# First weights folded by row parity, and chunks of x loaded in one transfer of 96 rows

**Trace summary.** The page is one execution under the profiler, slowest core; times in us unless marked ns, Lnnn a source line. Parts: engine busy times, 40 slices in busy tenths (PEclk is TensorE's granted clock), DMA queues, the critical chain, the costliest instruction groups (busy, mean ns, idle before and its releaser), DMA issues.

```text
span 1005.3 us, 16115 instructions
## 1 busy us (share of the span) xinstructions
PE 997.5 (99%) x6022; PEld 879.1 (87%) x6022; DVE 623.6 (62%) x1099; ACT 614.1 (61%) x1112; POOL 266.5 (27%) x204
## 2 busy tenths in 40 slices
PE   9999999999999999999999999999999999999998
PEld 4677888888898898888888889889889888989998
DVE  1888666666656666665666666665666666566532
ACT  4778666556656656655655655665665665565554
POOL 1123553222222222222222222222222222223220
PEclk9999999999999999999999999999999999999999
DMA  8883110100200100200100010010020010010000
GB/s 230 259 248 110 58 43 7 53 1 6 53 1 7 53 2 6 53 1 1 40 20 1 6 54 1 6 53 2 6 53 1 6 54 1 1 27 1 1 22 17
DMA packets 25260, 39.27 MB, mean 39 GB/s; under 512 B 3439, under 2 KB 16634, under 8 KB 25182
## 3 DMA queue, kind: packets, MB, share of 16 engines
q1 hardware_dynamic: 25182, 38.25, 13.3%
HBM read 25.76 MB, written 12.47 MB: 38 GB/s over the span
## 4 chain that ended last, share of the span: by engine, by line
PE 96%; DVE 1%; DMA 1%; ACT 1%; issue 0%; SPq 0%; ACTq 0%; DVEq 0%
PE p_h L464 25%; PE p_y2a L464 14%; PE p_y2b L464 14%; PE p_eo L464 13%; PE p_y1a L464 13%; PE p_y1b L464 13%; PE p_se L464 1%; PE p_so L464 1%; DVE h L949 1%; DMA alternating_sums<-m_row 1%; DMA x_raw<-x 0%; DMA stage_scratch<-wraw 0%; DVE g_lo L888 0%; DVE e_full L924 0%; DVE h L895 0%
## 5 line engine op out<-in xcount | busy, mean ns | idle before, releaser
L426 POOL TENSOR_TENSOR g_lo<-g,g_hi 128x512 fp32r<-128x512 f32 x176 | 228.6, 1299 | 623.9 <-DVE g_lo L888 621.1
L771 ACT ACTIVATE g<-p_h 128x512 f32<-128x512 f32 (+1 forms) x184 | 109.6, 596 | 329.7 <-PE p_h L464 329.7
L924 DVE SCALAR_TENSOR_TENSOR e_full<-xm,w1m,p_eo 128x256 f32<-128x256 f32 x183 | 87.8, 480 | 314.9 <-PE p_eo L464 314.8
L949 DVE SCALAR_TENSOR_TENSOR h<-a,h 128x512 f32<-128x512 f32 (+1 forms) x192 | 236.6, 1232 | 0.3 <-ACT a L763 0.3
L464 PE MATMUL p_h<-y_hi,wi_hi 128*128 128x512 f32 (+1 forms) x368 | 144.3, 392 | 0.8 <-ACT y_hi L786 0.8
L464 PE MATMUL p_h<-y_hi,wi_lo 128*128 128x512 f32 (+1 forms) x368 | 144.0, 391 | 0.0
L464 PE MATMUL p_h<-y_lo,wi_hi 128*128 128x512 f32 (+1 forms) x368 | 142.2, 392 | 0.0
L757 ACT ACTIVATE a<-h,half 128x512 f32<-128x512 f32 (+1 forms) x192 | 136.9, 713 | 3.1 <-DVE h L895 3.1
L888 DVE TENSOR_TENSOR g_lo<-h,g_hi 128x512 fp32r<-128x512 f32 (+1 forms) x192 | 132.8, 692 | 6.0 <-ACT g_hi L749 4.4
L778 ACT CAST g_hi<-g 128x512 fp32r<-128x512 f32 (+1 forms) x192 | 117.6, 612 | 5.4
L763 ACT ACTIVATE a<-a 128x512 f32<-128x512 f32 (+1 forms) x192 | 119.1, 620 | 0.0
(11 more groups left out here) (126 smaller groups left out, 2058.1 us busy)
## 6 DMA issues: line engine op xcount, KB each, us to landing
z<-stage_scratch SPq DMA_DIRECT2D x24, 256.0 KB, 3.6
out<-y_out SPq DMA_DIRECT2D x42, 128.0 KB, 2.3
x_raw<-x SPq DMA_DIRECT2D x16, 256.0 KB, 5.2
tw<-twid SPq DMA_DIRECT2D x24, 128.0 KB, 3.5
stage_scratch<-s SPq DMA_DIRECT2D x8, 384.0 KB, 3.9
wi_raw<-w_in SPq DMA_DIRECT2D x4, 512.0 KB, 8.1
wo_raw<-w_out SPq DMA_DIRECT2D x4, 512.0 KB, 6.8
wraw<-w_in SPq DMA_DIRECT2D x4, 512.0 KB, 4.7
```

The lines of the kernel that those rows point to most:

```text
L426: nc.gpsimd.tensor_tensor(g2_lo[l2 % 2][:, 0:w], g2[l2 % 2][:, 0:w], f32(g2_hi[l2 % 2][:, 0:w]), ALU.subtract).then_inc(g2_lo_done, 1)
L771: nc.scalar.activation(g2[n2 % 2][:, 0:w], h2_bank(n2)[:, 0:w], ACT.Prelu, alpha=0.01).then_inc(g2_done, 1)
L924: nc.vector.scalar_tensor_tensor(e_full[n % 2][:], xm[:], w1m[:, f:f + 1], eo_bank(n)[:, 0:PAIRS], ALU.mult, ALU.add).then_inc(e_done, 1)
L949: nc.vector.scalar_tensor_tensor(h1[m % 4][:, 0:w], a1[m % 2][:, 0:w], 1.0, h1[m % 4][:, 0:w], ALU.min, ALU.max).then_inc(g1_done, 1)
```

**Timings so far.**

- median of three runs: 1006.83 us
- profiled execution: time, span: 1007.11 us, 1005.3 us
- TensorE products busy: 997.5 us (99%)
- VectorE busy: 623.6 us (62%)
- ScalarE busy: 614.1 us (61%)
- GpSimd busy: 266.5 us (27%)
- chain that ended last, TensorE's share: 96%
- granted TensorE clock: 1.0

**Computes.**

```python
X = np.fft.fft(x, axis=1)          # x: 2 x 3008 x 256, float32
X = np.fft.fft(X, axis=2)
x = X.real.reshape(6016, 256)
h = x @ moe_w_in                   # 256 x 2048
g = np.where(h >= 1, h, np.where(h <= -1, 0.0, (h + 1) ** 2 / 4))
x = g @ moe_w_out                  # 2048 x 256
h = x @ moe2_w_in
return np.maximum(0.01 * h, h) @ moe2_w_out
```

**Change tried.** The cosines of one row of the weights' transform over columns k and 128 - k differ only by a sign, set by the parity of the row; with sines it is the same. Rows are therefore loaded in pairs (an even and an odd one on a partition), and one product of each parity with a matrix of 128 columns (cosines of 0 to 64, sines of 1 to 63, laid out as the code shows) gives all that the combinations need. The combinations themselves are left out of the weights: the products are copied from PSUM into `wi_raw` as they are, and the z of stage 2 is combined instead, by sums and differences of its columns c, c + 128, 128 - c and 256 - c (VectorE makes `ab` and the sums, GpSimd the differences, ScalarE the edge columns). All four quarters are folded ahead of stage 2. The `hi` parts are now made by VectorE and the `lo` parts by GpSimd, both from `wi_raw`. A chunk of x is one transfer; the first batch's brings 96 rows, and the padding begins at row 96. Of seven warm-up products five are left. The transfers of the sums stand elsewhere in SyncE's order.

```diff
-CW = 2 * P + 1
-XCUT = 64
-WARM = 7
+CW = P + 1
+PAD = 96
+WARM = 5
...
-FOLD_SLOT = {1: (2, 0), 2: (2, 1), 4: (3, 0), 6: (3, 1)}
+FOLD_SLOT = {1: 2, 3: 3}
...
-        p_fold = [[p_se, p_so], [p_eo, p_h2]]
-        odd_mask = c_raw[:, 0, 2 * P:CW]
+        p_fold = [[p_se, p_so], [p_eo, p_h2], p_y1, p_y2]
+        odd_mask = c_raw[:, 0, P:CW]
...
-            def load_x_top(c):
+            def load_x(c):
                 bt, i, b = c // NCH, c % NCH, c % NCH
+                rows = PAD if bt == 0 else NB
                 if bt == 1:
                     sp.wait_ge(st1_done, i + 1)
-                sp.dma_start(x_raw[b][0:XCUT, :, :], x_v[bt * NB:bt * NB + XCUT,
-                                                         i * CH:(i + 1) * CH, :]).then_inc(x_in[b], 16)
-
-            def load_x_rest(c):
-                bt, i, b = c // NCH, c % NCH, c % NCH
-                if bt == 0:
-                    sp.wait_ge(x_pad[b % 2], b // 2 + 1)
-                sp.dma_start(x_raw[b][XCUT:NB, :, :], x_v[bt * NB + XCUT:(bt + 1) * NB,
-                                                          i * CH:(i + 1) * CH, :]).then_inc(x_in[b], 16)
-
-            def load_x(c):
-                load_x_top(c)
-                load_x_rest(c)
+                sp.dma_start(x_raw[b][0:rows, :, :],
+                             x_v[bt * NB:bt * NB + rows, i * CH:(i + 1) * CH, :]).then_inc(x_in[b], 16)
...
-                sp.dma_start(wi_raw[:, :, t * 512:(t + 1) * 512], in_dram(w_in1, t)).then_inc(wi_in[t], 16)
+                sp.dma_start(wi_raw[:, :, t * 512:(t + 1) * 512],
+                             w_in1.rearrange("(p k) f -> p k f", p=P)[:, :, t * 512:(t + 1) * 512]).then_inc(wi_in[t], 16)
...
-            load_x_top(0)
             for c in range(NCH):
-                if c + 1 < NCH:
-                    load_x_top(c + 1)
-                load_x_rest(c)
-            sp.dma_start(c_raw[:], coltf.rearrange("(k p) c -> p k c", p=P)).then_inc(c_in, 16)
+                load_x(c)
+            sp.dma_start(c_raw[:], coltf.rearrange("(p k) c -> p k c", p=P)).then_inc(c_in, 16)
             load_wi(0)
             for q in range(2):
                 load_tw(q, q)
@@ -304,22 +298,24 @@
             load_wi(2)
             for c in range(NCH):
                 store_first(c)
+            load_wi(3)
+            store_m(0)
             sp.wait_ge(first_out, 16 * NCH)
             for q in range(2):
                 load_z(q, q, 0)
-            store_m(0)
+            store_m(1)
             store_stage1(0)
             store_stage1(1)
             load_m(0)
+            load_m(1)
             load_wo(0)
-            store_m(1)
             store_stage1(2)
-            load_wi(3)
-            load_m(1)
+            store_m(2)
             load_x(NCH)
             store_stage1(3)
             load_x(NCH + 1)
             store_stage1(4)
+            load_m(2)
             load_wo(1)
...
+            def fold_low(t):
+                pool.wait_ge(fold_hi, t + 1)
+                for kind, hi, lo in ((0, w1e_hi, w1e_lo), (1, w1o_hi, w1o_lo)):
+                    last = nc.gpsimd.tensor_tensor(part(lo, t), part(wi_raw[:, kind, :], t), f32(part(hi, t)),
+                                                   ALU.subtract)
+                last.then_inc(fold_lo, 1)
+
+            def z_minus(m, q, tile):
+                pool.wait_ge(z_sum, m + 1)
+                if tile > 0:
+                    pool.wait_ge(st2_done, m - 1)
+                out4 = zf[q][:].rearrange("p g (h c) -> p g h c", h=2)
+                nc.gpsimd.tensor_tensor(out4[:, :, ::-1, R1 + 1:P], ab[q][:, :, :, 1:R1], ab[q][:, :, :, P - 1:R1:-1],
+                                        ALU.subtract).then_inc(z_diff, 1)
+
+            fold_low(0)
+            for q in range(2):
+                z_minus(q, q, 0)
+            fold_low(1)
...
+                if c < NCH:
+                    pe.wait_ge(x_pad[c % 2], c // 2 + 1)
+                pe.wait_ge(x_in[c % NCH], 16 * (c // NCH) + 16)
                 if c >= NCH:
                     pe.wait_ge(s1_copied, c)
+                    pe.wait_ge(fold_raw, QUARTERS)
...
-            def fold_w(t, kind):
-                if t == 0 and kind == 0:
+            def fold_w(t):
+                if t == 0:
                     pe.wait_ge(c_in, 16)
-                if kind == 0:
-                    pe.wait_ge(wi_in[t], 16)
-                if t == 2 and kind == 0:
-                    pe.wait_ge(x1_lo_done, 1)
-                    pe.wait_ge(xm_in, 16)
-                elif t == 3:
-                    pe.wait_ge(fold_lo, 5 + kind)
-                cols = slice(kind * P, (kind + 1) * P)
+                pe.wait_ge(wi_in[t], 16)
+                if t > 1:
+                    pe.wait_ge(s1_copied, NCH + t - 3)
                 for k in range(2):
-                    last = mm(p_fold[t == 1][kind][:], c_raw[:, k, cols], wi_raw[:, k, t * 512:(t + 1) * 512],
-                              start=(k == 0), stop=(k == 1))
-                last.then_inc(fold_done, 1)
+                    mm(p_fold[t][k][:], c_raw[:, k, 0:P], wi_raw[:, k, t * 512:(t + 1) * 512], start=True,
+                       stop=True).then_inc(fold_done, 1)
...
-            for t in range(2):
-                for kind in range(2):
-                    fold_w(t, kind)
+            for t in range(QUARTERS):
+                fold_w(t)
...
+                pe.wait_ge(z_diff, m + 1)
                 pe.wait_ge(z_edge, m + 1)
                 if q == 0 and not first:
                     pe.wait_ge(x1_hi_done, 2 * tile)
                     pe.wait_ge(x1_lo_done, 2 * tile)
                     if tile == 1:
-                        pe.wait_ge(fold_lo, 2 * QUARTERS)
                         pe.wait_ge(xm_in, 16)
                     else:
                         pe.wait_ge(r_done, tile - 1)
                 elif q == 0:
-                    pe.wait_ge(fold_lo, 2)
+                    pe.wait_ge(fold_raw, 1)
...
-                        pe.wait_ge(fold_lo, max(f // 2 + 2, 4))
+                        pe.wait_ge(fold_lo, f // 4 + 1)
+                    if g == 0:
+                        pe.wait_ge(fold_raw, 2)
...
-                    if g in FOLD_SLOT:
-                        fold_w(*FOLD_SLOT[g])
...
-                act.wait_ge(z_in[q], 16 * (tile + 1))
+                act.wait_ge(z_sum, m + 1)
                 if not (tile == 0):
                     act.wait_ge(st2_done, m - 1)
-                nc.scalar.copy(zf[q][:, :, 0:D:P], z[q][:, :, 0:D:P]).then_inc(z_edge, 1)
+                nc.scalar.copy(zf[q][:, :, 0:P:R1], ab[q][:, :, :, 0])
+                nc.scalar.copy(zf[q][:, :, P:D:R1], ab[q][:, :, ::-1, R1]).then_inc(z_edge, 1)
...
-            def fold_out(t, kind):
-                act.wait_ge(fold_done, 2 * t + kind + 1)
-                if kind == 0:
-                    nc.scalar.copy(quarter(w1e_hi, t), folded(t, 0)).then_inc(fold_hi, 1)
-                else:
-                    nc.scalar.mul(quarter(w1o_hi, t), folded(t, 1), odd_mask).then_inc(fold_hi, 1)
-                    if t > 1:
-                        act.wait_ge(m_out[t % 2], 16 * (t // 2))
-                    nc.scalar.copy(m_row[:, t % 2, :], p_fold[t == 1][1][0:1, :]).then_inc(m_done, 1)
+            def fold_out(t):
+                act.wait_ge(fold_done, 2 * t + 1)
+                even, odd = quarter(wi_raw[:, 0, :], t), quarter(wi_raw[:, 1, :], t)
+                nc.scalar.copy(even[0:R1], folded(t, 0)[0:R1])
+                if t > 1:
+                    act.wait_ge(m_out[t - 2], 16)
+                nc.scalar.copy(m_row[R1:R1 + 1, t % 2, :], p_fold[t][0][R1:R1 + 1, :]).then_inc(m_done, 1)
+                act.wait_ge(fold_done, 2 * t + 2)
+                nc.scalar.mul(odd[R1:P], folded(t, 0)[R1:P], odd_mask[R1:P])
+                nc.scalar.copy(odd[0:R1], folded(t, 1)[0:R1])
+                nc.scalar.copy(even[R1:P], folded(t, 1)[R1:P]).then_inc(fold_raw, 1)
 
             for c in range(NCH):
                 copy_stage1(c)
-            fold_out(0, 0)
-            fold_out(0, 1)
-            fold_out(1, 0)
+            for t in range(3):
+                fold_out(t)
...
+            fold_out(3)
...
-                nc.vector.memset(x_raw[b][R1:P, :, :], 0.0).then_inc(x_pad[0], 1)
+                nc.vector.memset(x_raw[b][PAD:P, :, :], 0.0).then_inc(x_pad[0], 1)
...
-                nc.vector.tensor_tensor(zf[q][:, :, 1:P], z[q][:, :, 1:P], z[q][:, :, D - 1:P:-1], ALU.add)
-                nc.vector.tensor_tensor(zf[q][:, :, P + 1:D], z[q][:, :, 1:P], z[q][:, :, D - 1:P:-1],
-                                        ALU.subtract).then_inc(z_fold, 1)
-
-            def fold_out(t, kind):
-                dve.wait_ge(fold_hi, 2 * t + kind + 1)
-                if kind == 0:
-                    nc.vector.tensor_tensor(quarter(w1e_lo, t), folded(t, 0), f32(quarter(w1e_hi, t)),
-                                            ALU.subtract).then_inc(fold_lo, 1)
-                else:
```

(112 more changed lines are left out.)

**Effect.** The kernel now needs 3.8% more time.

The changed kernel takes 1044.99 us, the median of four runs (1044.39 to 1047.06), beside 1007.11 us before: a ratio of 1.0377 (95% interval 1.0357 to 1.0398). It is 38 us slower, where 1003.0 was forecast.

A forecast was written before the change was run, and what follows sets the result against it. TensorE was taken to set the pace where the change acts. The terms -2 - 3.4 + 0.7 + 1 were summed to about -3.8 us, giving 1003.0 us, range 999.8 to 1006.5.

The forecast's parts named there:

- an earlier chunk of x: First tile's slots: one round trip of the sums less ahead of the load frees quarter 2's folding, 2 us won.
- folding that leaves the slots of the first tile: First tile's slots: quarter 3's two folding pieces leave TensorE's chain of waits, 3.4 us won.
- 0.7 us lost ahead of stage 2: Prologue: ScalarE's five copies a quarter move stage 2 from 28.3 to about 29, eating the start's gain and 0.7 us more.
- 1 us lost to GpSimd: First slots: busy VectorE shares them with 3 us of GpSimd subtraction a quarter, so TensorE waits for VectorE, 1 us lost.
- The start: Prologue: two warm-up products of about 0.8 us each and an earlier first x give about 1 us.
- The way to slower that the prediction named: Stage 2 of each of eleven tiles waits some 0.6 us for z's halves, about 1010 us; slower had chance 0.08.

**Why the prediction was wrong.**

It forecast 1003.0 us and put 0.08 on slower; the kernel took 1044.99 beside 1007.11. Its sum was 2 us won by an earlier chunk of x, 3.4 us by folding that leaves the slots of the first tile, 0.7 us lost ahead of stage 2 and 1 us lost to GpSimd. That is 3.7 us won, not the 3.8 it states; the tenth changes nothing.

**The main cause: chunks of 94 rows.** The changed kernel loads each chunk of the second batch by one transfer of 94 rows, where there were two of 64 and 30. While nothing else moved, the rate was 51 to 53 GB/s at a share of 0.13 of the sixteen transfer engines, which is two of them. With the two transfers put back, and nothing else, the changed kernel took 1014.26 us, 30.7 less; with the one transfer alone, the kernel before went from 1007.25 to 1047.82. The count matters, not the size or the number of pieces: 90 and 4 rows took 1013.82 us, and 47 and 47 took 1102.51, with a share of 0.06, one engine. 96, 64 and 90 have large divisors up to 16 (16, 16 and 15), 94 has 2 and 47 has 1. The Trainium skill says this in "DMA: Bandwidth & Descriptors", section "Why a DMA increments its semaphore by 16 and not by 1": a transfer issued by SyncE runs on the largest number of engines up to 16 that divides the slowest dimension on both sides. The traces agree, with 0.13 for 94 rows and 0.06 for 47; the 15 engines of 90 rows are borne out only by the time.

**How two engines stop the whole first tile.** At 53 GB/s a chunk of 376 KB takes 7 us of both engines, and eight of them are to come in the first tile. Transfers issued behind them land late: loads of `wo_raw` took 13.0 us at the median where they took 6.8, and a store of stage 1 took 14.6. That fits a share of each later transfer that waits on these two engines, but the profile doesn't say which engines a transfer used. SyncE itself is held too: issuing one store took it 7.60 us where it had taken 0.40. TensorE did 172 products between 31 and 94 us where it had done 290; it was busy 42.1 of the 63 us instead of 61.4, with the clock down to 0.81 on average behind the waits.

**The step that failed.** The prediction said that the second batch's first chunk comes 2 us earlier, because one round trip of the sums less stands ahead of its load, and it put the step from two transfers to one at nothing; that step was worth 30.7 of the 37.9 us lost. It read the order of SyncE's program but not the row count on that path: the code takes 96 rows for the first batch and 94 for the second. The chunk was issued at 29.4 instead of 33.2 us, and its products ran at 40.75 instead of 37.92. The 2 us are not there with the two transfers put back either: the products then ran at 38.00 us. They no longer waited for the chunk; stage 2 had started 1.65 us later, and where the third quarter's folding had stood TensorE waited 0.8 and 0.9 us for VectorE's sums.

**GpSimd's subtractions, priced at 1 us, cost 3.6 to 4.6.** The prediction named this loss, waits for VectorE in the first slots, but put it at 1 us without working it out. In the trace VectorE's operations stand still while GpSimd subtracts: two operations on two SBUF operands took 1.77 us where they take 0.69 alone, and a cast 1.50 for 0.41, each beside one of the new subtractions. Without the subtractions of the last two quarters (and with 64 and 30 rows) the kernel took 1009.71 instead of 1014.26 us at the median, 1007.18 instead of 1010.8 between single runs at full clock, and TensorE's waits for VectorE's `g_lo` (the low part of the activations) fell from 3.3 to 1.0 us. The 3.4 us forecast for folding that leaves the slots became such waits: from the first to the third chunk of the second batch the kernel before took 15.35 us, the changed one with 64 and 30 rows 16.79, and without the subtractions 12.97. The Trainium skill, "SBUF — State Buffer", section "Who interferes with whom", states that a VectorE instruction with two SBUF inputs contends with a GpSimd instruction that reads SBUF, and that this contention is an exclusive lock. The trace agrees, with 1.77 beside 0.69 us.

**ScalarE ahead of stage 2, priced at 0.7 us, cost 1.5.** The direction was right: fifteen copies of half a microsecond stand ahead of the edge columns of z that stage 2 needs. They moved stage 2 from 28.33 to 29.86 us, not to 29, since the copies come one behind the other at about 3 us a quarter (20.32, 23.40 and 26.36 us). TensorE idles 2.6 us there. What the clock does behind this wait may explain the 2.5 us that are left with the other two causes taken out (1009.71 beside 1007.19): the one run of eleven that kept the full clock took 1007.18, and in the profiled one, at half clock, the second batch's first chunk started 2.8 us later than at full clock (40.80 and 38.00). No run isolates it. Even at full clock that kernel is only as fast as the one before: the 2.4 us that the folding then gives back are gone again, with this later stage 2 and with 1.6 us lost between the third and the last chunk, whose cause stays open.

**What was right.** The start gained 1.3 us (about 1 was forecast), and the folding left the slots. The way to slower that the prediction named, stage 2 of eleven tiles waiting for z, didn't happen: from 180 to 260 us the kernel before did 496 products and the changed one 497, TensorE busy all 80 us in both. The loss lies in the first tile alone.

**What to carry to other kernels.**

When a change merges or cuts a transfer, work out the row count of each call it makes, the last batch's too, and give it a large divisor up to 16: here 94 rows in one piece cost 40.6 us, and 90 and 4 cost nothing that showed beside 64 and 30. If a stretch stands still with a constant low transfer share, multiply it by 16: 0.13 is two engines, and transfers queued behind are then late without being the cause. And work moved to GpSimd is priced by what VectorE loses while GpSimd runs, not by GpSimd's idle time.

**What the runs showed of the hardware.**

Behind transfers on two engines the engine that issues was held up as well: SyncE spent 7.60 us on one store's issue that took 0.40 before. With 64 and 30 rows, VectorE's operations on two SBUF operands that started beside a subtraction of GpSimd ended some 0.6 us after it, while an addition with one operand in PSUM kept its 0.42 us beside the subtraction of `wo_lo`; GpSimd's own subtractions took 1.72 to 1.73 us where another of the same size took 1.26. The clock fell to 0.50 after a single wait of 3.2 us ahead of stage 2 in the profiled execution without the subtractions and stayed there for the seven microseconds after, while with the same wait at 2.7 us it stayed at 1.00 in the profiled execution with them.
